# Two layers' matmuls side by side, each over 64 rows of the array

**Profiler page.** How to read it: one execution, slowest core, us unless ns; L and a number is a source line. 1 busy time by engine, 2 the same in 40 slices (tenths; PEclk the granted TensorE clock), 3 DMA queues, 4 the chain that set the end, 5 groups by cost and what they waited for, 6 DMA issues and landing times.

```text
span 1236.8 us, 19336 instructions
## 1 busy us (share of the span) xinstructions
PE 1200.6 (97%) x5234; PEld 977.6 (79%) x5234; DVE 1166.7 (94%) x1878; ACT 1169.7 (95%) x2197; POOL 1130.1 (91%) x892
## 2 busy tenths in 40 slices
PE   6977999999999999999999999999999999999998
PEld 4644888888888888888888888888888888888876
DVE  8999999999999999999999999999999999999933
ACT  6899999999999999999999999999999999999954
POOL 7889999999999999999999999999998999966664
PEclk9999999999999999999999999999999999999999
DMA  8763241233223133321412333132333221010000
GB/s 198 177 144 67 51 87 39 55 73 88 60 56 78 39 75 73 73 60 48 94 45 61 73 81 67 44 74 57 68 73 73 61 52 44 14 22 23 5 22 18
DMA packets 64774, 80.79 MB, mean 65 GB/s; under 512 B 15832, under 2 KB 42200, under 8 KB 64408
## 3 DMA queue, kind: packets, MB, share of 16 engines
q1 hardware_dynamic: 63464, 77.59, 27.1%
q0 software_dynamic: 1200, 1.97, 1.3%
HBM read 57.49 MB, written 9.98 MB: 55 GB/s over the span
## 4 chain that ended last, share of the span: by engine, by line
PE 90%; DVE 4%; ACT 2%; issue 2%; POOL 1%; DMA 0%; DVEq 0%; ACTq 0%; POOLq 0%
PE h L757 9%; PE acc L774 9%; PE acc L764 9%; PE acc L771 9%; PE acc L768 9%; PE acc L765 9%; PE h L761 9%; PE h L758 9%; PE h L759 9%; PE h L760 9%; DVE early L1262 1%; DVE early L1256 0%; DVE early L1286 0%; ACT early L1009 0%; DVE q_recip L1270 0%
## 5 line engine op out<-in xcount | busy, mean ns | idle before, releaser
L684 POOL TENSOR_TENSOR g_lo<-late,g_hi 128x512 fp32r<-128x512 f32 x255 | 343.8, 1348 | 57.9 <-ACT g_hi L1046 39.5
L674 POOL TENSOR_TENSOR g_lo<-early,g_hi 128x512 fp32r<-128x512 f32 x256 | 345.5, 1350 | 4.4 <-ACT g_hi L1023 4.4
L757 PE MATMUL h<-x_hi,w_in_hi 128*128 128x512 f32 x511 | 202.5, 396 | 19.9 <-DVE early L1286 18.9
L1294 DVE SCALAR_TENSOR_TENSOR late<-late,h 128x512 f32<-128x512 f32 x256 | 174.9, 683 | 42.2 <-ACT late L1034 40.9
L764 PE MATMUL acc<-g_hi,w_out 128*128 128x512 f32 x512 | 200.9, 392 | 0.8 <-DVE x_lo L1300 0.7
L771 PE MATMUL acc<-g_lo,w_out 128*128 128x512 f32 x512 | 199.9, 391 | 1.4 <-POOL g_lo L674 1.4
L774 PE MATMUL acc<-g_lo,w_out 128*128 128x512 f32 x512 | 199.6, 390 | 1.2 <-POOL g_lo L674 1.2
L765 PE MATMUL acc<-g_hi,w_out 128*128 128x512 f32 x512 | 199.5, 390 | 0.0
L768 PE MATMUL acc<-g_hi,w_out 128*128 128x512 f32 x512 | 199.5, 390 | 0.0
L758 PE MATMUL h<-x_lo,w_in_hi 128*128 128x512 f32 x511 | 199.1, 390 | 0.0
L759 PE MATMUL h<-x_hi,w_in_lo 128*128 128x512 f32 x511 | 199.0, 389 | 0.0
(11 more groups left out here) (114 smaller groups left out, 2415.8 us busy)
## 6 DMA issues: line engine op xcount, KB each, us to landing
mix_w<-mix_weights SPq DMA_DIRECT2D x75, 192.0 KB
mix_w<-mix_weights SPq DMA_DIRECT2D x75, 144.0 KB
x_win<-in_x SPq DMA_DIRECT2D x15, 393.0 KB, 3.1
mix_w<-mix_weights SPq DMA_DIRECT2D x60, 96.0 KB
mix_w<-mix_weights SPq DMA_DIRECT2D x60, 72.0 KB
late<-late SPq DMA_DIRECT2D x32, 128.0 KB, 2.3
out_y<-late SPq DMA_DIRECT2D x16, 256.0 KB, 2.0
x_tail_hi<-tail_hi SPq DMA_DIRECT2D x60, 64.0 KB, 2.0
```

What stands on the lines that cost most here:

```text
L674: nc.gpsimd.tensor_tensor(g1_lo[p][:, :], neg_g[p], g1_hi[p][:, :].bitcast(F32), ALU.subtract).then_inc(g1_lo_ready, 1)
L684: nc.gpsimd.tensor_tensor(g2_lo[p][:, :], gate[p], g2_hi[p][:, :].bitcast(F32), ALU.subtract).then_inc(g2_lo_ready, 1)
L757: pe.matmul(out[:, :], w_hi[:, cols], hi[:, :], start=True, stop=False)
```

**Starting point.**

| | before |
|---|---|
| time, median of 3 runs | 1240.17 us (1239.45 to 1240.96) |
| span of the profiled execution | 1236.8 us |
| TensorE busy, matmuls | 1200.6 us (97%), 5234 |
| VectorE busy | 1166.7 us (94%), 1878 |
| ScalarE busy | 1169.7 us (95%), 2197 |
| GpSimd busy | 1130.1 us (91%), 892 |
| chain that ended last | TensorE 90%, VectorE 4%, ScalarE 2% |

**Reference program.**

```python
def _moe_ref(x, w_in, w_out, a, b):
    h = x @ w_in                                  # 192 -> 2048
    h2 = h * h
    h3 = h2 * h
    P = a[0] + a[1] * h + a[2] * h2 + a[3] * h3
    Q = 1.0 + np.abs(b[0]) * np.abs(h) + np.abs(b[1]) * h2
    g = P / (Q + 1e-06)
    return (g @ w_out).astype(np.float32)         # 2048 -> 192

def _moe2_ref(x, w_in, w_out):
    h = x @ w_in
    relu6 = np.clip(h + 3.0, 0.0, 6.0)
    g = h * relu6 / 6.0
    return (g @ w_out).astype(np.float32)
```

**Patch.** In every turn in which all four parts of both layers are due, TensorE now runs `both_layers`. It splits each matmul over its 128 rows into two over 64 rows, and issues a matmul of one layer on rows 0 to 63 alternately with one of the other layer on rows 64 to 127. In the second half of each pairing the layers change sides. Matmuls that go to the same bank from different rows are kept apart by three new semaphores. The half of `x_tail_lo` with the low rows of `w_in_tail` is left out for both layers; for layer 2 the low rows now lie in partitions 64 to 127. ScalarE, VectorE and GpSimd get another order in a turn: `gate_start` and `gate_h` come first, `gate_h` one turn later than before, and `den_absolute` and `den_log` come last on ScalarE for the same step. Hunks that only move the waits of the four parts into functions of their own are left out.

```diff
@@ -30,6 +30,8 @@
 SHIFT = 6
 A_TAPS = 4
 FIRST, LAST = -1, NB
+LOW, HIGH = slice(0, D2), slice(D2, P)
+LO_ROWS = (LOW, HIGH)
 
 
 def part_blocks(part):
...
@@ -276,6 +281,9 @@
         def has2(s, c, back=0):
             return 0 <= s * NC + c - SHIFT - back < CHUNKS
 
+        def paired(s, c):
+            return s * NC + c - SHIFT - OUT2_LAG
+
         def is_block(n):
             return 0 <= n < NB
 
@@ -294,10 +302,10 @@
         OUT1_LAG = 4
         IN2_LAG = 1
         OUT2_LAG = 3
-        LN_LAG = 1
         EXP_LAG = 1
         G1_HI_LAG = 2
         RELU_LAG = 1
+        GATE_LAG = 1
         G2_HI_LAG = 1
         M_LAG = 1
         G_LAG = 1
@@ -596,11 +604,19 @@
                 nc.gpsimd.tensor_tensor(w_in_lo[m][:, cols], in_slot[:, cols], w_in_hi[m][:, cols].bitcast(F32),
                                         ALU.subtract).then_inc(in_lo[m], 1)
 
-            def split_tail(m, i):
+            def split_tail(m, i, before=0, before2=0):
                 cols = fourth(F, i)
+                rows = LO_ROWS[m]
                 pool.wait_ge(tail_w_hi[m], i + 1)
-                nc.gpsimd.tensor_tensor(w_in_tail[m][0:D2, cols], tail_slot[0:D2, m, cols],
-                                        w_in_tail[m][0:D2, cols].bitcast(F32), ALU.subtract).then_inc(tail_w_lo[m], 1)
+                if m == 1:
+
+                    pool.wait_ge(g1_lo_ready, before)
+                    if before2 > 0:
+                        pool.wait_ge(g2_lo_ready, before2)
+                nc.gpsimd.tensor_tensor(w_in_tail[m][rows, cols], tail_slot[rows, m, cols],
+                                        w_in_tail[m][rows, cols].bitcast(F32), ALU.subtract).then_inc(tail_w_lo[m], 1)
+                if m == 1:
+                    pool.wait_ge(tail_w_lo[m], i + 1)
 
             def split_out(m, i):
                 pool.wait_ge(out_hi[m], i + 1)
@@ -719,10 +735,10 @@
                     for i in IN1_LO.get(n, ()):
                         split_in(0, i)
                         split_tail(0, i)
+                    for m, i in TAIL_LO.get(n, ()):
+                        split_tail(m, i, n - G1_LO_LAG + 1, n - NC - SHIFT - G2_LO_LAG + 1)
                     for m, i in IN_LO.get(n, ()):
                         split_in(m, i)
-                    for m, i in TAIL_LO.get(n, ()):
-                        split_tail(m, i)
                     for m, i in OUT_LO.get(n, ()):
                         split_out(m, i)
                     if n == SUM_1:
@@ -739,8 +755,8 @@
 
                 for c in range(NC):
                     add_result(c)
+                    g1_rest(c)
                     g2_rest(c)
-                    g1_rest(c)
                     x2_rest(c)
                     x2_sum(c)
                     mixing(c)
@@ -759,6 +775,34 @@
                 pe.matmul(out[:, :], w_lo[:, cols], hi[:, :], start=False, stop=False)
                 pe.matmul(out[:, :], w_tail[:, cols], x_tail_hi[:, :], start=False, stop=False)
                 return pe.matmul(out[:, :], w_tail[:, cols], x_tail_lo[:, :], start=False, stop=True)
+
+            def half_product(out, w, xs, c, rows, first):
+                cols = slice(c * P, (c + 1) * P)
+                hi, lo, x_tail_hi, x_tail_lo = (x[rows, :] for x in xs)
+                w_hi, w_lo, w_tail = (part[rows, cols] for part in w)
+                yield pe.matmul(out[:, :], w_hi, hi, start=first, stop=False)
+                yield pe.matmul(out[:, :], w_hi, lo, start=False, stop=False)
+                yield pe.matmul(out[:, :], w_lo, hi, start=False, stop=False)
+                yield pe.matmul(out[:, :], w_tail, x_tail_hi, start=False, stop=False)
+                if not first:
+                    yield pe.matmul(out[:, :], w_tail, x_tail_lo, start=False, stop=True)
+
+            def half_main_hi(acc, w, hi, c, rows, first):
+                yield pe.matmul(acc[0][:, :], w[rows, c, 0:P], hi[rows, :], start=first and c == 0, stop=False)
+                yield pe.matmul(acc[0][:, :], w[rows, c, 2 * P:2 * D], hi[rows, :], start=False, stop=False)
+
+            def half_main_lo(acc, w, lo, c, rows, last):
+                yield pe.matmul(acc[0][:, :], w[rows, c, 0:P], lo[rows, :], start=False, stop=last and c == NC - 1)
+
+            def half_tail(acc, w, hi, lo, c, rows, first):
+                yield pe.matmul(acc[1][:, :], w[rows, c, P:2 * P], hi[rows, :], start=first and c == 0, stop=False)
+                yield pe.matmul(acc[1][:, :], w[rows, c, P:2 * P], lo[rows, :], start=False,
+                                stop=not first and c == NC - 1)
+
+            def side_by_side(low, high):
+                for pair in zip(low, high):
+                    last = pair
+                return last
 
             def second_main_hi(acc, w, hi, c):
                 pe.matmul(acc[0][:, :], w[:, c, 0:P], hi[:, :], start=c == 0, stop=False)
...
@@ -908,7 +969,59 @@
                     for _ in range(times):
                         pe.matmul(h2, w_in_hi[0][:, 0:P], x1[0][0][:, :], start=True, stop=True)
 
+                def both_layers(c):
+                    wait_layer1_in(c)
+                    wait_layer2_in(c)
+                    out1, in1, x_1 = h1_bank(s, c), (w_in_hi[0], w_in_lo[0], w_in_tail[0]), x1[(s + 1) % 2]
+                    n2 = c - SHIFT - IN2_LAG
+                    out2, in2, x_2 = h2, (w_in_hi[1], w_in_lo[1], w_in_tail[1]), x2[(s if n2 >= 0 else s - 1) % 2]
+                    m = paired(s, c)
+                    _, last = side_by_side(half_product(out1, in1, x_1, c, LOW, True),
+                                           half_product(out2, in2, x_2, n2 % NC, HIGH, True))
+                    last.then_inc(products_begun, 1)
+
+                    n1 = c - OUT1_LAG
+                    p1, p2 = n1 % NC, (c - SHIFT - OUT2_LAG) % NC
+                    sums1 = acc1, w_out[0], g1_hi[p1 % 2]
+                    sums2 = acc2, w_out[1], g2_hi[p2 % 2]
+                    tails1 = acc1, w_out[0], g1_hi[p1 % 2], g1_lo[p1 % 2]
+                    tails2 = acc2, w_out[1], g2_hi[p2 % 2], g2_lo[p2 % 2]
+                    wait_sums1_hi(c)
+                    wait_sums2_hi(c)
+                    pe.wait_ge(acc1_added, count(NC, s + 1, n1))
+                    if m > 0:
+                        pe.wait_ge(acc2_added, count(NC, s, c - SHIFT - OUT2_LAG))
+                    side_by_side(half_main_hi(*sums1, p1, LOW, True), half_main_hi(*sums2, p2, HIGH, True))
+
+                    pe.wait_ge(products_begun, m + 1)
+                    second, first = side_by_side(half_product(out2, in2, x_2, n2 % NC, LOW, False),
+                                                 half_product(out1, in1, x_1, c, HIGH, False))
+                    first.then_inc(h1_ready, 1)
+                    second.then_inc(h2_ready, 1)
+
+                    pe.wait_ge(g1_lo_ready, count(NC, s + 1, n1 + 1))
+                    pe.wait_ge(g2_lo_ready, count(NC, s, c - SHIFT - OUT2_LAG + 1))
+                    _, last = side_by_side(half_main_lo(acc1, w_out[0], g1_lo[p1 % 2], p1, LOW, False),
+                                           half_main_lo(acc2, w_out[1], g2_lo[p2 % 2], p2, HIGH, False))
+                    last.then_inc(mains_begun, 1)
+                    if p1 == 0 and has1(s, c, OUT1_LAG + NC):
+                        pe.wait_ge(x2_parts_ready, count(1, s, 1))
+                    _, last = side_by_side(half_tail(*tails1, p1, LOW, True), half_tail(*tails2, p2, HIGH, True))
+                    last.then_inc(tails_begun, 1)
+
+                    pe.wait_ge(mains_begun, m + 1)
+                    side_by_side(half_main_hi(*sums2, p2, LOW, False), half_main_hi(*sums1, p1, HIGH, False))
+                    side_by_side(half_main_lo(acc2, w_out[1], g2_lo[p2 % 2], p2, LOW, True),
+                                 half_main_lo(acc1, w_out[0], g1_lo[p1 % 2], p1, HIGH, True))
+                    pe.wait_ge(tails_begun, m + 1)
+                    second, first = side_by_side(half_tail(*tails2, p2, LOW, False), half_tail(*tails1, p1, HIGH, False))
+                    first.then_inc(acc1_added, 1)
+                    second.then_inc(acc2_added, 1)
+
                 for c in range(NC):
+                    if has1(s, c) and has2(s, c, OUT2_LAG):
+                        both_layers(c)
+                        continue
                     layer1_in(c)
                     layer2_in(c)
                     layer2_out(c)
@@ -1001,12 +1114,12 @@
                         p = (c - lag) % 2
                         act.activation(den[p], den[p], ACT.Abs).then_inc(den_abs, 1)
 
-                def den_log(c):
-                    if has1(s, c, LN_LAG):
-                        act.wait_ge(den_abs, count(NC, s + 1, c - LN_LAG + 1))
-                        if has1(s, c, LN_LAG + 1):
-                            act.wait_ge(recip_ready, count(NC, s + 1, c - LN_LAG))
-                        act.activation(log_q, den[(c - LN_LAG) % 2], ACT.Ln, bias=Q_ONE).then_inc(log_ready, 1)
```

(92 more changed lines are left out.)

**Predicted.** The prediction took a new ring through TensorE, ScalarE and VectorE to bound the kernel: 9.47 us for two chunks, 4.74 us each, about 0.21 us more over 231 chunks, 49 us. It predicted 1289 us, 8 times in 10 between 1245 and 1335.

**Outcome.** The edit cost 8.4% of the run time.

The kernel takes 1343.79 us after the change (1343.48 to 1345.08, 4 runs) against 1240.31 us before in the same session: 1.0836 times as long, with a 95% interval of 1.0821 to 1.0851, or 103.5 us more.

The account below looks back on a forecast made before the run.

Parts of the forecast that it names:

- the mechanism: Where both layers run: a new ring around h2 through TensorE, ScalarE and VectorE sets the pace, 4.74 us a chunk.
- the size, 49 us: Over the 231 chunks in which both layers run: each grows by about 0.21 us, 49 us in all.
- the sum of the chain: Ring from products back to products: 2.70, 2.24, 3.77, 0.68 and some 0.08 us, together 9.47 us for two chunks.
- the turns between blocks: Turns between blocks: nothing was added for them, and the rest of the kernel was taken as unchanged.
- The doubling of the stretch: TensorE's matmul pairs: halves not running side by side would nearly double the stretch; chance a few per cent.
- The chain over two turns: From h2's products over ScalarE, VectorE and gate_h back to TensorE: 9.47 us for two chunks, 4.74 us each.
- that around `gate_h`: Between gate_h, which frees h2, and TensorE's next products: some 0.08 us of handing over, estimated.
- The ScalarE operations: Gate, denominator, reciprocal and numerator on ScalarE: about 0.52 us each, 0.68 us for the last, 2.24 us until den_sign.
- VectorE's six: Six VectorE operations from den_sign until the next gate_h: 4.37 us for seven less 0.60 us, 3.77 us.
- The way to the other side: VectorE's own 4.46 us a chunk is the limit: 231 x 0.07 us gained, about 1224 us; faster by over 0.2%: 0.20.

**Why the prediction was wrong.**

It said slower, to 1289 us, with 1245 to 1335 us as the range; the kernel took 1343.8 us. The direction and the mechanism were right; the size, 49 us where 103.5 us were lost, was not. Two steps failed: the sum of the chain came out 0.24 us too short for two turns, 28 us in all, and nothing was added for the turns between blocks, where 26 us more were lost.

The main cause is that a turn is no longer set by TensorE's work but by chains that run round three engines and close on themselves. Before, TensorE did 20 matmuls of 0.227 us in each turn without a gap, 4.53 us. After, it does 19 pairs of 0.228 us, 4.33 us of work, in 4.97 us. The chain that binds goes from the first pair of the products (the matmuls that make h) over eleven pairs (2.79 us), four ScalarE operations up to `num_start` (2.18 us), `den_sign` and five more VectorE operations (3.78 us) and `gate_h` (0.68 us), with handing over in between, back to the products two turns later: 9.68 us in this stretch of the trace, 9.71 us in another and as the mean of the undisturbed turns.

- **Half-height pairs cost no more than full-height matmuls.** The forecast assumed 0.227 us; they took 0.228 us. The doubling of the stretch, to which it gave a few per cent, did not come.
- **Less work on TensorE was worth nothing as such.** One pair more behind the products left the kernel at 1342.4 us; the left-out product put back, a pair more before their end, made it 1367.2 us. Only pairs inside the chain count, at half their length, since the chain spans two turns: 231 x 0.228 / 2 = 26 us expected, 23 us measured. So leaving the product out did save 23 us, because it shortened the chain.
- **The chain over two turns was forecast and is there.** With one ScalarE operation of 0.52 us taken out of it, by putting `num_start` ahead of `recip_estimate`, two turns became 0.53 us shorter and the kernel took 1282.2 us.
- **The first step that failed: the terms of the chain were too small by 0.24 us.** The forecast summed 9.47 us; the turns measure 9.71 us for two. In an undisturbed stretch of 9.71 us the products took 2.82 us where 2.70 us was summed (0.08 us of it is TensorE starting again after a wait: its first step is 0.31 us instead of 0.23 us). The handing over from ScalarE to `den_sign`, 0.11 us, was not in the sum, and that around `gate_h` was 0.07 us longer. The ScalarE operations were 0.06 us shorter, and VectorE's six took the 3.77 us forecast. This is 0.12 us a turn, 28 us in all.
- **The second, of about the same size: it added nothing for the turns between blocks.** The forecast subtracted a turn of before, 4.53 us, from an undisturbed turn after. But the 4.53 us already held all disturbances: VectorE's turns were 4.37 us with longer ones between, and TensorE, always behind with its work, was busy for 600.0 of 600 us all the same. In the chain after they come on top. The regular turn after is 4.86 us and the mean 4.97 us: 0.11 us, 26 us in all. An estimated 19 us of it stands in the one turn at each block's start (6.21 against 4.86 us, once in 16 turns), and part of that is a new wait: the pairs that begin a new block's sums, which must wait for the last block's sums to be read, were put between the halves of the products. With the products ahead of them at that one turn the kernel took 1331.2 us, 12.6 us less, and the turn went from 6.21 to 5.21 us.
- **The account.** 49 us forecast, 28 us of terms too small and 26 us between blocks make 103 us. They are differences along one line, from the turn of before over the forecast and the regular turn to the mean turn, so that they must add up to the 0.44 us a turn, 102 us; what the sum says is that the loss stands in these turns.
- **The change is two losses, not one.** With the new orders of ScalarE, VectorE and GpSimd but TensorE's old program the kernel took 1290.9 us: a second chain, of one turn and 4.63 us, runs from `gate_start` through `num_start`, `den_sign`, `den_absolute`, `g2_round` and `den_log`. With `num_start` first it took 1249.9 us; the 10 us left over the kernel before were not taken apart. The forecast did not name this chain. In the changed kernel every other turn is that long, 4.64 us, and fell to 4.38 us when `num_start` went first. The pairs added 53 us on top of the orders. The pairs without the new orders took 1453.2 us, so the orders were the better answer to the pairs.
- **The way to the other side, 1224 us, was not reached.** By the forecast's estimate VectorE's own work, 4.46 us a turn, would have let 16 us be gained. With `num_start` first, the products ahead of the sums at a block's start and one pair less before the products' end the kernel took 1268.8 us, still 1.023 times the time before.

No run leaves out the wait of `den_sign` for `num_start`. The two read the same PSUM bank of h, one on VectorE and one on ScalarE, and the wait keeps them apart. The Trainium skill, PSUM — Partial Sum Buffer, section "PSUM bank collisions raise a hardware error ⚠️", says that the hardware does not arbitrate between two engines on one bank. No run here shows that. Another way to keep them apart would be a second copy of h; it was not tried.

**What to carry to other kernels.**

When the engine that sets the pace is made faster, look for the longest chain that closes on itself through the others' fixed orders, divide it by the turns it spans, and compare that with the pace of before. Making two results ready together and later, as these side-by-side halves did, can lengthen such chains even where it saves work; what counted here is the time from a buffer's release to its next release, not the engine's sum. And a mean turn of an engine that never stops holds all disturbances, while a chain's undisturbed length does not: compare mean with mean.

**What had not been expected of the hardware.**

Two matmuls over 64 rows each, on different halves of the array and into different PSUM banks, took 0.228 us a pair, with a weight load each (184 ns recorded, against 188 ns for 128 rows): packing them was free to within 1%. In the stretches read, the step from the first pair to the second after an idle TensorE was 0.30 to 0.31 us instead of 0.23 us, so each of these stops cost about 0.08 us on top of its wait. With one pair, 0.26 us, between the last use of a bank by one half and its first use by the other, the steps grew by 0.14 us together; with two pairs between there was no such loss.
